# Complex-decay attention, mixture of experts and MLP on one core: squares of the second frame on VectorE, no state products in block 0, idle matmuls before the first transposition, and another order of calls

### What does this kernel compute?

```python
mag = np.sqrt(a_re * a_re + a_im * a_im)
scale = np.minimum(mag, 0.999) / (mag + 1e-06)
a_re_n, a_im_n = (a_re * scale, a_im * scale)
for t in range(S):                      # 768 steps, 2 x 8 heads, D = 48
    new_re = ar * S_re - ai * S_im      # ar, ai: a_re_n, a_im_n at t
    new_im = ar * S_im + ai * S_re
    kv = np.einsum('bhd,bhe->bhde', k[:, :, t], v[:, :, t])
    S_re, S_im = (new_re + kv, new_im)
    y[:, :, t] = np.einsum('bhd,bhde->bhe', q[:, :, t], S_re)
# x: y as 1536 tokens of 384
h = np.maximum(np.einsum('ecd,edf->ecf', disp, w1), 0.0)   # 8 experts, 384 -> 1024 -> 384
y = np.einsum('ecf,efd->ecd', h, w2)
h = x @ w_in                                               # 384 -> 2048 -> 384
g = np.maximum(h, 0.0) + alpha * np.minimum(h, 0.0)
out = g @ w_out
```

### What was edited?

The squares of part 2 (the second frame's decays) go from ScalarE to VectorE. In block 0 of frame 0, where the state is zero, `apply_group` leaves out its products with the state. TensorE gets groups of four 128 x 128 matmuls whose result is not used: 18 groups at its start, five more behind the first two sums, one ahead of the first transposition. The calls of ScalarE, VectorE and TensorE are put in another order, in the first frame so that block 0 goes ahead of block 1 (`exps`, `sin_cos`, `scale`), with waits added that the new order needs.

```diff
@@ ScalarE @@
             table(LOGS)
             square(0)
+            logs(0)
+            inverses(0)
             square(1)
-            logs(0)
+            correction(0)
+            angle(0)
             logs(1)
-            inverses(0)
             inverses(1)
-            correction(0)
+            exps(0, 0)
             correction(1)
-            angle(0)
+            sin_cos(0, 0)
             angle(1)
-            squares(2)
-            exps(0, 0)
+            logs(2)
             exps(0, 1)
-            sin_cos(0, 0)
-            sin_cos(0, 1)
-            logs(2)
             inverses(2)
             q_evacuate(0, 2)
             correction(2)
+            sin_cos(0, 1)
...
@@ VectorE @@
+            def re_im_squares(n):
+                dve.wait_ge(a_dma[n], 32)
+                TT(part(lr, n), part(th, n), part(th, n), ALU.mult)
+                TT(part(t1, n), part(aa, n), part(aa, n), ALU.mult).then_inc(squared_by_dve, 1)
...
                 dve.wait_ge(added, ROT_FREE + 8 * f + (g + 1 - 4))
+                if 8 * f + g >= 4:
+                    dve.wait_ge(transposed, 8 * f + (g + 1 - 4))
...
             re_square(0)
             abs_square(0)
             re_square(1)
+            tangent(0)
             abs_square(1)
-            tangent(0)
+            clip_log(0)
+            correct_log(0)
+            re_im_squares(2)
+            squared_sum(2)
+            clip_log(1)
+            phase(0, 0)
             tangent(1)
-            clip_log(0)
-            clip_log(1)
-            correct_log(0)
             correct_log(1)
-            squared_sum(2)
-            phase(0, 0)
             scale(0, 0)
-            phase(0, 1)
-            scale(0, 1)
             rotate(0, 0)
             rotate(0, 1)
+            rotate(0, 2)
             k_evacuate(0, 0)
...
@@ TensorE @@
+            def idle_matmuls():
+
+                for _ in range(4):
+                    MM(YB[:, 0:P], lhsT=ident[:, :], rhs=ident[:, :], start=True, stop=True)
...
+                first = f == 0 and j == 0
                 for i in range(G4):
                     h = g % 2 * G4 + i
                     for r in ROW_HALVES:
-                        MM(YB[r, h * D:(h + 1) * D], lhsT=sc[:, g % 2, i * P + r.start:i * P + r.stop],
-                           rhs=values(f, g, i), start=True, stop=False)
-                    for r in ROW_HALVES:
+                        x = MM(YB[r, h * D:(h + 1) * D], lhsT=sc[:, g % 2, i * P + r.start:i * P + r.stop],
+                               rhs=values(f, g, i), start=True, stop=first)
+                    for r in ROW_HALVES if not first else ():
                         x = MM(YB[r, h * D:(h + 1) * D], lhsT=qT[:, g % 4, i * P + r.start:i * P + r.stop],
                                rhs=w[:, b * UW + h * D:b * UW + (h + 1) * D], start=False, stop=True)
...
+            idle_matmuls()
+            idle_matmuls()
...
+            Th_sums(0, 0)
             L_sums(0, 0)
+            idle_matmuls()
...
             L_sums(0, 1)
-            Th_sums(0, 0)
+            idle_matmuls()
+            transpose_group(0, 0)
             Th_sums(0, 1)
-            transpose_group(0, 0)
             transpose_group(0, 1)
+            add_group(0, 0)
+            add_group(0, 1)
+            transpose_group(0, 2)
             score_group(0, 0)
-            transpose_group(0, 2)
+            add_group(0, 2)
             score_group(0, 1)
+            add_group(0, 3)
             apply_group(0, 0)
...
```

More of the change, by code:

```diff
@@ L177, in fused_attention_moe_mlp @@
         im_squared, re_squared, u_ready = sem("im_squared"), sem("re_squared"), sem("u_ready")
-        squared_later = sem("squared_later")
+        squared_later, squared_by_dve = sem("squared_later"), sem("squared_by_dve")
         logs_ready, inv_abs_ready, inv_ready, delta_ready = (
@@ L515, in _ @@
             correction(2)
+            sin_cos(0, 1)
+            q_evacuate(0, 3)
+            y_evacuate(0, 0)
+            angle(2)
+            exps(1, 0)
+            q_evacuate(0, 4)
             squares(3)
[L517 to L520, removed]
             q_evacuate(0, 5)
-            y_evacuate(0, 0)
             exps(1, 1)
+            q_evacuate(0, 6)
+            y_evacuate(0, 1)
             logs(3)
-            q_evacuate(0, 6)
             sin_cos(1, 0)
+            y_evacuate(0, 2)
             q_evacuate(0, 7)
-            y_evacuate(0, 1)
             inverses(3)
+            q_evacuate(1, 0)
             k_evacuate(1, 0)
-            q_evacuate(1, 0)
             correction(3)
-            y_evacuate(0, 2)
+            sin_cos(1, 1)
+            k_evacuate(1, 1)
             q_evacuate(1, 1)
-            k_evacuate(1, 1)
-            sin_cos(1, 1)
-            k_evacuate(1, 2)
             y_evacuate(0, 3)
-            q_evacuate(1, 2)
             angle(3)
             exps(2, 0)
+            q_evacuate(1, 2)
+            k_evacuate(1, 2)
             y_evacuate(1, 0)
+            exps(2, 1)
+            k_evacuate(1, 3)
             q_evacuate(1, 3)
-            k_evacuate(1, 3)
-            exps(2, 1)
+            q_evacuate(1, 4)
             k_evacuate(1, 4)
-            q_evacuate(1, 4)
             k_evacuate(1, 5)
@@ L550, in _ @@
             y_evacuate(1, 1)
-            sin_cos(2, 0)
             q_evacuate(1, 6)
             k_evacuate(1, 6)
+            sin_cos(2, 0)
+            q_evacuate(1, 7)
             k_evacuate(1, 7)
-            q_evacuate(1, 7)
+            xT_evacuate(0)
+            xT_evacuate(1)
             y_evacuate(1, 2)
-            xT_evacuate(0)
+            k_evacuate(2, 0)
             q_evacuate(2, 0)
-            k_evacuate(2, 0)
-            xT_evacuate(1)
+            xT_evacuate(2)
             sin_cos(2, 1)
+            q_evacuate(2, 1)
+            xT_evacuate(3)
             k_evacuate(2, 1)
-            q_evacuate(2, 1)
-            xT_evacuate(2)
+            y_evacuate(1, 3)
+            xT_evacuate(4)
             q_evacuate(2, 2)
             k_evacuate(2, 2)
-            y_evacuate(1, 3)
-            xT_evacuate(3)
+            q_evacuate(2, 3)
+            xT_evacuate(5)
             k_evacuate(2, 3)
-            xT_evacuate(4)
-            q_evacuate(2, 3)
+            q_evacuate(2, 4)
+            xT_evacuate(6)
+            k_evacuate(2, 4)
             y_evacuate(2, 0)
-            k_evacuate(2, 4)
-            q_evacuate(2, 4)
             q_evacuate(2, 5)
+            xT_evacuate(7)
             k_evacuate(2, 5)
-            xT_evacuate(5)
-            xT_evacuate(6)
             y_evacuate(2, 1)
-            xT_evacuate(7)
+            q_evacuate(2, 6)
             k_evacuate(2, 6)
-            q_evacuate(2, 6)
             xT_evacuate(8)
             q_evacuate(2, 7)
+            xT_evacuate(9)
             k_evacuate(2, 7)
-            xT_evacuate(9)
             y_evacuate(2, 2)
@@ L678, in abs_square @@
                 TT(part(t1, n), part(t1, n), part(lr, n), ALU.add).then_inc(u_ready, 1)
+            def re_im_squares(n):
+                dve.wait_ge(a_dma[n], 32)
+                TT(part(lr, n), part(th, n), part(th, n), ALU.mult)
+                TT(part(t1, n), part(aa, n), part(aa, n), ALU.mult).then_inc(squared_by_dve, 1)
             def squared_sum(n):
-                dve.wait_ge(squared_later, n - 1)
+                if n == 2:
+                    dve.wait_ge(squared_by_dve, 1)
+                else:
+                    dve.wait_ge(squared_later, n - 2)
                 TT(part(t1, n), part(t1, n), part(lr, n), ALU.add).then_inc(u_ready, 1)
@@ L743, in rotate, with q_evacuate @@
                 x.then_inc(rot_ready, 1)
+            def q_evacuate(f, g):
+                dve.wait_ge(transposed, 8 * f + (g + 1))
+                if 8 * f + g >= 4:
+                    dve.wait_ge(applied, QT_FREE + 8 * f + (g + 1 - 4))
+                dve.tensor_copy(qT[:, g % 4, :], TRQ[0:DP, :]).then_inc(q_out, 1)
             def k_evacuate(f, g):
-                if f >= 1:
-                    return
                 dve.wait_ge(transposed, 8 * f + (g + 1))
@@ L750, in k_evacuate, with y_evacuate, xT_evacuate @@
                 dve.tensor_copy(kT[:, g % 2, :], TRK[0:DP, :]).then_inc(k_out, 1)
-            def first_q_evacuate(g):
-                dve.wait_ge(transposed, g + 1)
-                dve.tensor_copy(qT[:, g, :], TRQ[0:DP, :]).then_inc(q_out, 1)
+            def y_evacuate(f, u):
+                dve.wait_ge(applied, QT_FREE + 8 * f + (2 * u + 2))
+                dve.tensor_copy(rows(f, u // 2, u % 2), YB[:, 0:UW]).then_inc(y_out, 1)
+            def xT_evacuate(t):
+                dve.wait_ge(xT_made, t + 1)
+                dve.wait_ge(logits_made, XT_FREE + t + 1 - 2)
+                dve.tensor_copy(xT[:, t % 2, :], XB[:, 0:DM]).then_inc(xT_out, 1)
             def mask_scores(f, g):
@@ L766, in state @@
                 dve.wait_ge(added, ROT_FREE + 8 * f + (2 * u + 2))
+                if f >= 1 and u < 2:
```

(256 more changed lines are left out.)

1 line of the change is left out of this document (removed).

### Where does the old version spend its time?

One profiled execution on the slowest core, in us unless ns is written; L12 is line 12 of the kernel. 1 busy time (PEld: TensorE's weight loads), 2 busy tenths in 40 slices (PEclk: granted clock), 3 DMA queues, 4 the chain that ended last, 5 costly groups with the idle time before them and its releaser, 6 DMA issues.

```text
span 516.7 us, 9892 instructions
## 1 busy us (share of the span) xinstructions
PE 453.3 (88%) x3712; PEld 409.2 (79%) x3712; DVE 347.3 (67%) x551; ACT 269.9 (52%) x425; POOL 40.1 (8%) x50
## 2 busy tenths in 40 slices
PE   0439989999940699999999989999999999999995
PEld 0227878899830499999999988999989999899985
DVE  2589898863350477777777767787747887478751
ACT  5999998564450466666666653333333333343312
POOL 3000000000037700000000000000030000200002
PEclk9969999999965699999999999999999999999999
DMA  8990000100015886667666672332333333210001
GB/s 310 421 369 2 4 3 3 3 3 3 3 31 200 277 266 196 178 204 217 204 198 198 182 225 67 110 105 91 93 122 115 99 99 108 94 68 1 0 1 63
DMA packets 27149, 63.75 MB, mean 123 GB/s; under 512 B 7894, under 2 KB 9430, under 8 KB 27100
## 3 DMA queue, kind: packets, MB, share of 16 engines
q1 hardware_dynamic: 25564, 58.34, 35.4%
q0 software_dynamic: 1536, 4.74, 2.4%
HBM read 58.28 MB, written 4.76 MB: 122 GB/s over the span
## 4 chain that ended last, share of the span: by engine, by line
PE 82%; DVE 5%; issue 4%; DMA 3%; POOL 3%; ACT 2%; SPq 0%; POOLq 0%; DVEq 0%; ACTq 0%
PE banks L1291 17%; PE banks L1289 17%; PE banks L1290 17%; PE banks L1299 8%; PE banks L1073 4%; PE banks L1300 4%; PE banks L1028 3%; PE banks L1096 2%; PE banks L1059 2%; POOL rows_by_slot L390 2%; PE banks L1099 2%; PE banks L1062 2%; DMA th<-a_im_rows 1%; PE banks L1109 1%; PE banks L1122 1%
## 5 line engine op out<-in xcount | busy, mean ns | idle before, releaser
L944 DVE TENSOR_TENSOR w_lo<-raw_early,w_hi 128x768 fp32r<-128x768 f32 x84 | 80.1, 957 | 30.0 <-ACT w_hi L599 29.0
L644 ACT ACTIVATE g_hi<-g_all 128x512 fp32r<-128x512 f32 x48 | 30.3, 632 | 119.0 <-DVE g_all L1001 119.0
L599 ACT ACTIVATE w_hi<-raw_early 128x768 fp32r<-128x768 f32 x84 | 70.3, 843 | 32.1 <-PE banks L1300 31.9
L1289 PE MATMUL banks<-w_hi,g_hi 128*128 128x384 f32 x192 | 65.1, 339 | 0.5 <-DVE g_lo L1003 0.5
L1291 PE MATMUL banks<-w_hi,g_lo 128*128 128x384 f32 x192 | 65.0, 339 | 0.0
L1290 PE MATMUL banks<-w_lo,g_hi 128*128 128x384 f32 x192 | 64.9, 338 | 0.0
L1299 PE MATMUL banks<-h_hi_lo,w_hi 128*128 128x448 f32 x192 | 64.0, 378 | 0.4 <-DVE h_hi_lo L964 0.4
L1003 DVE TENSOR_TENSOR g_lo<-g_all,g_hi 128x512 fp32r<-128x512 f32 x48 | 33.2, 693 | 44.2 <-ACT g_hi L644 44.2
L1289 PE MATMUL banks<-ys_hi,w_hi 128*128 128x512 f32 x144 | 56.1, 390 | 1.5 <-DVE ys_lo L978 1.5
L1291 PE MATMUL banks<-ys_hi,w_lo 128*128 128x512 f32 x144 | 57.1, 397 | 0.0
L1290 PE MATMUL banks<-ys_lo,w_hi 128*128 128x512 f32 x144 | 56.8, 394 | 0.0
(11 more groups left out here) (146 smaller groups left out, 930.4 us busy)
## 6 DMA issues: line engine op xcount, KB each, us to landing
raw_early<-weights SPq DMA_DIRECT2D x84, 384.0 KB, 3.5
raw_late<-weights SPq DMA_DIRECT2D x28, 384.0 KB, 3.1
xq<-q_rows SPq DMA_DIRECT2D x3, 776.0 KB, 16.5
xq<-rows_by_slot SPq DMA_DIRECT2D x12, 194.0 KB, 4.2
kk<-k_rows SPq DMA_DIRECT2D x3, 768.0 KB, 17.9
vv<-v_rows SPq DMA_DIRECT2D x3, 768.0 KB, 19.3
aa<-a_re_rows SPq DMA_DIRECT2D x2, 768.0 KB, 10.9
th<-a_im_rows SPq DMA_DIRECT2D x2, 768.0 KB, 12.1
```

Of the source, the lines that this page charges most:

```text
L599: A(wh[:, slot, :], raw[slot], ACT.Copy).then_inc(w_hi, 1)
L644: A(gh[:, c % GBUF, :], gg[:, c % GBUF, :], ACT.Copy).then_inc(g_hi, 1)
L944: TT(wl[:, slot, :], raw[slot], wh[:, slot, :].bitcast(F32), ALU.subtract).then_inc(w_lo, 1)
L1289: MM(o, lhsT=whi, rhs=mhi, start=first, stop=False)
```

### What were the times without the change?

| what | before |
|---|---|
| median of 3 runs | 519.65 us (518.85 to 520.82) |
| the profiled execution, its own time | 518.74 us |
| its span | 516.7 us |
| busy over the span: TensorE, VectorE, ScalarE | 453.3, 347.3, 269.9 us |
| 13 to 26 us: TensorE, VectorE, ScalarE busy of 13 us; granted clock | 6.55, 6.64, 12.93; 1.00 |
| 26 to 39 us, the same | 4.51, 11.01, 12.92; 0.67 |
| 39 to 52 us, the same | 11.96, 12.09, 12.94; 0.93 |
| 70 to 90 us: TensorE, VectorE, ScalarE busy of 20 us; granted clock | 20.00, 17.66, 17.41; 1.00 |
| last attention output evacuated (starts at) | 143.87 us |

### What was expected?

A ScalarE chain with TensorE's sums was taken to bound the start, TensorE the stage from about 52 us; 4.3 + 1 + 1.5 = 6.8 us, less 1.3 us for gaps, gave 514.2 us, range 510 to 518.

### Faster or slower?

Run time stayed within half a per cent, down by 0.22%.

The changed kernel takes 518.51 us (median of 22 runs, 517.26 to 519.91) against 519.64 us (22 runs, 518.21 to 521.88): ratio 0.9978, 95% interval 0.9967 to 0.9988. That is 1.1 us faster, where 5.4 us were forecast.

A forecast was written before the change was run, and what follows sets the result against it.

The forecast's parts named there:

- the 1.3 us taken off for gaps: Attention stage: gaps brought by the new order, with VectorE busy 17.64 of 20 us, cut the 6.8 us gain by 1.3 us.
- The head start of 4.3 us, first transposition near 29.7 us: Start of frame 0: block 0's sines and cosines no longer wait for both blocks, so the first transposition comes 4.3 us earlier.
- A head start survives to the end of the stage: Attention stage from about 52 us: TensorE is busy without a gap, so a head start should last where it stays fed.
- The squares: Moving them to VectorE's idle time takes 2.9 us off ScalarE's full list, which the 4.3 us head start covers in part.
- The clock, 1 us: TensorE's start: idle matmuls keep the clock up, so sums and first transpositions get shorter, perhaps 1 us more on the path.
- The state products, 1.5 us: Block 0 of frame 0: products left out save 1.9 us of TensorE over sixteen heads, counted as 1.5 us.
- The table load more: ScalarE's start: one table load more, at 1.28 us, before block 0's sines and cosines, which should end near 27 us.
- The strongest way to the other side: Frame 1: the new order starves TensorE; ten gaps of 1 us would give 523 us; chance of slower 0.06.

### Why was the prediction wrong?

**The measured outcome and its main cause.** The change was forecast to take 5.4 us off and took 1.1 us off (518.51 us, ratio 0.9978, interval 0.9967 to 0.9988). The reordered calls do make block 0 ready earlier, but the 72 idle matmuls that the change puts at TensorE's start (to keep its clock up; nothing uses their result) took 19.16 us and ended at 23.49 us, 8 us after the inputs of the first sums were there (15.54 us). TensorE works through its list in order, so the sums waited, and ScalarE waited 4.84 us for them. With the idle matmuls left out the changed kernel took 515.98 us (ratio to before 0.9938, interval 0.9916 to 0.9960), with half of those at the start 516.51 us (0.9907 to 0.9982). So of the 4.3 us by which the forecast missed, 2 to 2.5 are the idle matmuls; the rest fits the terms for the clock (1 us) and the state products (1.5 us), which brought little or nothing; what the 1.3 us taken off for gaps measured no run separates. The step that failed first is this: the prediction counted the idle matmuls as a gain in clock and gave their own length no place in the chain. It could have been counted. Four transposition pieces took 0.58 us at the full clock in the profile before, so 144 pieces are about 21 us (an estimate; measured 19.16), from 4.3 us on.

**The head start of 4.3 us, first transposition near 29.7 us.** The size was right, for a kernel whose TensorE is free. The chain of the kernel before was read wrong in part: up to the first transposition it was taken to run through ScalarE and TensorE's sums. But the sines of block 0 ended at 31.81 us, and the first rotation waited on for VectorE, whose list had the phase and the scaling of block 1 ahead of it:

```profile
30.89 0.92 ACT L474 ACTIVATE cos_sin<-cos_sin,half_pi 128x768 f32<-128x768 f32 x1
```

```profile
31.16 0.95 DVE L689 TENSOR_TENSOR xq<-xq,aa 128x768 f32<-128x768 f32 x1
32.03 0.95 DVE L690 TENSOR_TENSOR kk<-kk,t 128x768 f32<-128x768 f32 x1
32.90 0.55 DVE L741 TENSOR_TENSOR q_rot<-xq,cos_sin 128x384 f32<-128x384 f32 x1
```

The new order moves both out of the way. The prediction let sine and cosine of block 0 end near 27 us and the scaling start near 27 us, behind the gate of q, k and v that the DMA queue opens only after its weight loads. With half the starting idle matmuls the sines ended at 27.29 us, the scaling started at 27.01 us after a wait of 2.23 us for that gate, and the first transposition at 30.02 us. In the changed kernel itself sines and cosines ended at 32.25 us and the first transposition started at 33.37 us, 0.6 us earlier than before in place of 4.3.

**A head start survives to the end of the stage.** The prediction reasoned that TensorE is busy without a gap from 52 us on. That reading was wrong: in the kernel before TensorE was busy 16.31 of 18 us from 52 to 70 us, and without a gap only from 70 us on. In the new order it had more gaps (34.53 of 40 us busy from 40 to 80 us, 37.27 before), while VectorE was busy 39.54 and ScalarE 39.82 of 40 us. What carries through is another checkpoint, the first rotation of frame 1, 0.10 us behind ScalarE's sines of that frame. In five variants of the new order, with all, half or none of the starting idle matmuls, with the state products back, and with half of them and the squares back, the last output came 74.56 or 74.57 us behind it. The lead at the first rotation of frame 0 does not carry in full: with half the starting idle matmuls it was 3.35 us on the changed kernel, and 2.78 us at frame 1 and at the end; with the squares put back as well 1.87 us of it were lost at the first rotation and 1.05 us at the end.

Against the kernel before, the lead with half the starting idle matmuls was 3.97 us at the first rotation, 1.31 us at frame 1's first and 3.75 us at the last output. That the first and the last agree, and agree with the forecast, is in part luck: behind frame 1's first rotation the new order is 2.44 us shorter (74.57 against 77.01 us), perhaps in part because more of frame 1's scaling now stands ahead of that rotation. Of the change, neither the idle matmuls nor the state products nor the squares make these 2.44 us, since they stay when each is taken back; what is left is the order of the calls with its waits, which no run here takes back.

**The squares.** 2.9 us off ScalarE were counted as partly covered by the head start. With nine idle groups and the squares back on ScalarE the kernel took 517.55 against 516.51 us, and the last output came 1.05 us later: this move is worth about 1 us. With all idle matmuls and the squares back it took 520.68 us, 2.2 us more than the changed kernel; at like mean clocks 1.2 to 1.5 us, the rest with executions in which TensorE's clock fell. So the move earns 1 to 1.5 us; the idle matmuls ate more.

**The clock, 1 us.** It was counted from eight slow pieces of the sums; slow in the kernel before were the first four (2.90 us) and part of the next (2.23 us), the others took 1.45 us for four. The slow pieces did become fast (the sums 1.46 us for four in place of 2.90, the first transpositions 0.65 in place of 1.10 us), but between them TensorE waited anyway. With half the starting idle matmuls, which kept the first sums fast, the stage ended 0.32 us earlier than with none, and the medians (516.51 and 515.98 us) show no gain. What the fast transpositions alone are worth stays open: with half the starting idle matmuls they were slow (1.10 us) as with none, and no pair of runs separates them. The Trainium skill, page "TensorE: Matmul & The Clock Gate", section "What's actually happening", says that the throttled state is the default and that activity releases it; the trace agrees: the first four pieces without idle matmuls ahead took 2.90 us, with them 1.46 to 1.53 us.

**The state products, 1.5 us.** Next to nothing. With them back the kernel took 518.76 against 518.51 us and the last output came at the same time within 0.01 us: block 0 runs where TensorE has gaps. Their block of idle matmuls was 0.44 us shorter in that execution and ScalarE waited 0.36 us for TensorE at 59.85 us, so up to about 0.4 us may be theirs. They were priced as if TensorE set the pace there.

**The table load more.** The count (one more, 17 in place of 16) and the price of 1.28 us held: in the changed kernel an activation ends at 28.54 us, the load lasts from 28.55 to 29.83, and the next activation starts at 29.85. The Trainium skill, page "ScalarE: Activation LUTs", section "What ACT_TABLE_LOAD costs", gives about 1.28 us for the load and 1.38 us more for a drain; the load agrees with this trace, the drain does not show in it, and the measurement decides.

**The strongest way to the other side** was a TensorE starved in frame 1. Part of it is there: frame 1's first rotation starts at 68.33 us, 1.47 us later than before, and TensorE stood still for 2.75 of the 20 us from 70 to 90 us, where before it had no gap. It cost far less than the ten gaps of 1 us that were reckoned, as the stage still ended 0.97 us earlier.

### What carries over to other kernels?

Work that is there only to keep a clock up has a length, and on an engine that takes its list in order it must end before the first real input is ready: count the pieces, and put that number beside the time at which the inputs come. If a change also makes those inputs come earlier, the same filler that was harmless before becomes the bottleneck. Work taken off an engine counts only in the stretch where that engine sets the pace; here the products left out of block 0 gave next to nothing, although TensorE is 88% busy over the whole span. And a lead is best read late: among the kernels with the new order the first rotation of frame 1 told the end of the stage to 0.01 us where the clock did not fall behind it, while that of frame 0 missed it by 0.6 to 0.8 us.

### What did the runs show of the hardware?

- The granted clock column reads 1.00 in this kernel until its first fall, also where the durations say otherwise: without idle matmuls the stretch from 15.6 to 18.3 us is given as 1.00, yet four sum pieces took 2.90 us in it, as many as at a granted 0.50 later (2.93 us) and twice the 1.46 us of the changed kernel. At the start of a program durations tell more than that column.
- One 128x128 by 128x128 fp32 matmul with its weight load took two pieces of about 0.116 us once the clock was up (40 pieces in 4.63 us), so idle matmuls of this shape cost about 0.23 us each. The block at the start took longer, and not always the same: 144 pieces 19.16, 18.72 and 18.34 us in three executions, 72 pieces 10.45 and 10.94 us in two.
- Executions of one kernel with a lower mean granted clock were longer: the changed kernel 519.41 us at 0.962 to 0.964 against 518.15 at 0.968 or 0.969; without idle matmuls 518.15 us at 0.952 (three) against 515.60 at 0.957 to 0.960 (seven).
- Of 11 executions of the kernel before with 18 idle groups one ran at a granted clock of about 0.65 from 8 us on and took 687.0 us, the others 518.7 to 521.0 us.
